# Attention and two mixture-of-experts layers on one core: routing in three parts, another order at the last slot and for the first weight transfers

## The diff under test

Five things are changed.

1. **Routing in parts.** The tiles are put in the order in which their scores come (GATE_ORDER) and cut into three parts of 9, 4 and 4 tiles (`PARTS`). The best expert, the counts and the place are worked out for part 0 in steps 248 to 252 and for part 1 in steps 253 and 254, and only part 2 behind the last step. The gate tiles of the third batch come three steps earlier.
2. **The last four tiles** are transposed into four PSUM banks, copied by ACT and DVE in turn to `x2e`, and multiplied then.
3. **Two tables.** The token table is made first (24 columns), and the gather waits for it alone. The weight table (48 columns) follows. The number of the slot and of the place are worked out apart. The first expert's split is put behind `routed`, and the rows' low part after its second quarter.
4. **The last slot.** The output products of slot end-1 are cut in halves with the hidden transposes of `end` between them. `end` has its own tiles `end_hsTh`, `end_hsTl` and its own PSUM bank, and its registers are loaded ahead of the loop.
5. **Start.** All 8 chunks of w1[0] are asked for at once on SP's queue (chunks 3 to 7 into space of w2's high parts), two of them no longer on ACT's queue, and the direct transfers and stores follow.

```diff
+        x2e, _ = place("x2e", [P, J, BANK], F32, h_at)
-        w1raw_more, _ = place("w1raw_more", [P, BANK], F32, h_at + 4 * 4 * BANK + 4 * 3 * D)
+        w1raw_more, _ = place("w1raw_more", [P, CF, BANK], F32, w2_at)
-        GATE_AT = {STEPS - XS + (b + 1) * CF + 3 + j: b * J + j for b in range(B - 1) for j in range(J)}
+        GATE_AT = {STEPS - XS + (b + 1) * CF + (3 if b + 2 < B else 0) + j: b * J + j for b in range(B - 1) for j in range(J)}
+        PARTS = [(0, 2 * J + 1), (2 * J + 1, 3 * J + 1), (3 * J + 1, NT)]
+        LAST = STEPS - XS + (B - 1) * CF
...
+            def ranks(part):
+                a, b = PARTS[part]
+                pe.wait_ge(onehot_ready, part + 1)
+                o = PS[:, 1, a * E:b * E]
+                mm(o, lower[:, :], onehot[:, a:b, :].rearrange("p t e -> p (t e)"), start=True, stop=False)
+                mm(o, ones[:, :], ahead[:, a:b, :].rearrange("p t e -> p (t e)"), start=False, stop=True).then_inc(ranks_done, 1)
...
+                if i == LAST + 1:
+                    pe.wait_ge(onehot_ready, 1)
...
+            for j in range(J):
+                t = XT - J + j
+                pe.wait_ge(acc_done, (E - 1) * XT + t + 1)
+                for c in range(CD):
+                    last = tr(PS[:, 4 + j, c * P:(c + 1) * P], acc[:, t, c * P:(c + 1) * P], ident[:, :])
+                last.then_inc(x2e_done, 1)
...
+                last = mm(PS[:, 6, 0:SLOTS], place_tok[:, t, :], in_slot[:, t, :], start=(t == 0), stop=(t == NT - 1))
+            last.then_inc(table_done, 1)
+            pe.wait_ge(weights_ready, 1)
+            for t in range(NT):
+                last = mm(PS[:, 7, 0:2 * SLOTS], place_lo[:, t, :], place_v[:, t, :, :], start=(t == 0), stop=(t == NT - 1))
             last.then_inc(table_done, 1)
...
+            slot_hidden(end, end_load)
+            pe.wait_ge(split2_lo, next_load * 4 + 4)
+            pe.wait_ge(hsT_lo, end)
+            pe.wait_ge(ys_ready, end - 1)
+            slot_sums(next_load, range(CF // 2), hsTh, hsTl, 5)
             slot_hidden_transposes(end)
-            slot_output(end, load)
+            slot_sums(next_load, range(CF // 2, CF), hsTh, hsTl, 5).then_inc(slot_done, 1)
+            pe.wait_ge(split2_lo, end_load * 4 + 4)
+            pe.wait_ge(hsT_lo, end + 1)
+            slot_sums(end_load, range(CF), end_hsTh, end_hsTl, 6).then_inc(slot_done, 1)
...
+                if i == LAST:
+                    dve.wait_ge(pool_made, MADE_ALL)
+                    link(V.tensor_scalar(ahead[:, 0, :], first_score[:, :], 0.0, None, ALU.mult))
+                    scores(0)
+                    counts_ahead(0)
+                if i == LAST + 3:
+                    places(0)
+                if i == LAST + 4:
+                    lanes(0)
+                if i == LAST + 5:
+                    scores(1)
+                    counts_ahead(1)
+                if i == STEPS - 2:
+                    places(1)
```

More of the change, by code:

```diff
@@ L965, in _ @@
                     gate_transposes()
+                if i == STEPS - 2:
+                    late = PARTS[2][0]
+                    pe.wait_ge(onehot_ready, 2)
+                    mm(PS[:, 2, late * E:(NT + 1) * E].rearrange("p (t e) -> p t e", e=E), ones[:, :],
+                       ahead[:, late, :].unsqueeze(1).to_broadcast([P, J + 1, E]), start=True, stop=False)
+                    ranks(1)
                 for fc in states_out_at(i):
@@ L1028, in _ @@
-            mm(PS[:, 1, 0:NT * E], ones[:, :], flat, start=True, stop=True).then_inc(counts_done, 1)
-            mm(PS[:, 0, 0:NT * E], lower[:, :], flat, start=True, stop=False)
-            for t in range(NT - 1):
-                later = NT - 1 - t
-                last = mm(PS[:, 0, (t + 1) * E:NT * E].rearrange("p (t e) -> p t e", e=E), ones[:, :],
-                          onehot[:, t, :].unsqueeze(1).to_broadcast([P, later, E]), start=False, stop=(t == NT - 2))
-            last.then_inc(counts_done, 1)
@@ new lines, in _ @@
+            for j in range(J):
+                k = NT - J + j
+                pe.wait_ge(x2e_ready[j], 1)
+                for c in range(CD):
+                    last = mm(PS[:, 3, k * 2 * E:(k + 1) * 2 * E], x2e[:, j, c * P:(c + 1) * P], gw2[:, c, :],
+                              start=(c == 0), stop=(c == CD - 1))
+                last.then_inc(lg2_done, 1)
+            pe.wait_ge(onehot_ready, 3)
+            mm(PS[:, 2, late * E:NT * E], lower[:, :], onehot[:, late:NT, :].rearrange("p t e -> p (t e)"), start=False, stop=False)
@@ new lines, in _ @@
+            for t in range(late, NT):
+                last = mm(PS[:, 2, (t + 1) * E:(NT + 1) * E].rearrange("p (t e) -> p t e", e=E), ones[:, :],
+                          onehot[:, t, :].unsqueeze(1).to_broadcast([P, NT - t, E]), start=False, stop=(t == NT - 1))
+            last.then_inc(ranks_done, 1)
+            for t in range(NT):
+                if t == 0:
+                    pe.wait_ge(places_ready, 1)
+                if t == late:
+                    pe.wait_ge(places_ready, 2)
+                last = mm(PS[:, 6, 0:SLOTS], place_tok[:, t, :], in_slot[:, t, :], start=(t == 0), stop=(t == NT - 1))
@@ L1054, in slot_hidden @@
             def slot_hidden(s, load):
-                pe.wait_ge(split1_lo, load * 4 + 4)
+                first = isinstance(s, int) and s == 0
+                if not first:
+                    pe.wait_ge(split1_lo, load * 4 + 4)
                 pe.wait_ge(xgT_lo, s + 1)
-                if not (isinstance(s, int) and s == 0):
+                if not first:
                     pe.wait_ge(hs_ready, s)
@@ L1061, in slot_hidden @@
                 for c in range(CD):
+                    if first:
+                        pe.wait_ge(split1_lo, load * 4 + (c + 1))
                     for half in range(2):
@@ L1468, in _ @@
             relu_h(end)
-            high_hsT(end)
+            high_hsT(end, end_hsTh)
         @block.vector
@@ new lines, in counts_ahead, with place_ranks @@
+            def counts_ahead(part):
+                a, b = PARTS[part]
+                for t in range(a + 1, b + 1):
+                    ins = V.tensor_tensor(ahead[:, t, :], ahead[:, t - 1, :].bitcast(F32), picked[:, t - 1, :], ALU.add)
+                    if t < b:
+                        link(ins)
+                    else:
+                        ins.then_inc(onehot_ready, 1)
+            def place_ranks(part):
+                a, b = PARTS[part]
+                n = b - a
+                dve.wait_ge(ranks_done, part + 1)
+                link(V.tensor_tensor(work[:, a:b, :], PS[:, 2 if part == 2 else 1, a * E:b * E].rearrange("p (t e) -> p t e", t=n), picked[:, a:b, :], ALU.mult))
+                link(V.reduce_sum(r_s[:, 5, a:b], work[:, a:b, :], AX.X))
+                link(V.tensor_copy(r_i[:, a:b], r_s[:, 5, a:b]))
+                link(V.tensor_scalar(r_j[:, a:b], r_i[:, a:b], 7, None, ALU.logical_shift_right))
+                link(V.tensor_copy(pick[:, a:b, E], r_j[:, a:b]))
+                link(V.scalar_tensor_tensor(out=r_s[:, 7, a:b], in0=pick[:, a:b, E], scalar=-float(P), in1=r_s[:, 5, a:b],
+                                            op0=ALU.mult, op1=ALU.add))
@@ new lines, in place_tokens, with places, lanes @@
+            def place_tokens(part):
+                for t in range(*PARTS[part]):
+                    last = V.tensor_scalar(place_tok[:, t, :], iota_q[:, :], r_s[:, 7, t:t + 1], tok_id[:, t:t + 1],
+                                           ALU.is_equal, ALU.mult)
+                return last
+            def places(part):
+                place_ranks(part)
+                link(place_tokens(part))
+            def lanes(part):
+                a, b = PARTS[part][0], PARTS[part][1] if part == 0 else NT
+                return V.tensor_scalar(place_lo[:, a:b, :], place_tok[:, a:b, :].bitcast(F32), 0.0, None, ALU.is_gt)
```

241 lines of the change are left out of this document (122 added, 119 removed).

## The program it belongs to

```python
x = attn_out.transpose(0, 2, 1, 3).reshape(B * S, H * D)      # 2304 x 512
# first layer: every expert on every row, P from softmax and 8 rounds of row/column scaling
for e in range(E):
    h = np.maximum(x @ w1[e], 0.0); out += P[:, e:e + 1] * (h @ w2[e])
# second layer
logits = x @ w_gate; e_idx = np.argmax(logits, axis=1)
gate_w = softmax(logits)[arange(N), e_idx]
eom = 1.0 / (1.0 + np.exp(-(x @ w_output_gate)))
for e in range(E):
    mask = e_idx == e
    out[mask] = gate_w[mask, None] * eom[mask, e, None] * (np.maximum(x[mask] @ w1[e], 0.0) @ w2[e])
```

## Baseline

| | |
|---|---|
| median of 3 runs | 1589.41 us (1587.93 to 1589.81) |
| profiled execution, its own time | 1587.42 us |
| span in the profile | 1585.7 us |
| PE busy | 1537.2 us (97%) |
| DVE, ACT busy | 665.1 us (42%), 493.1 us (31%) |

### Profiler output for the unedited kernel

The page is one execution under the profiler, slowest core; times in us unless marked ns, Lnnn a source line. Parts: engine busy times, 40 slices in busy tenths (PEclk is TensorE's granted clock), DMA queues, the critical chain, the costliest instruction groups (busy, mean ns, idle before and its releaser), DMA issues.

```text
span 1585.7 us, 20540 instructions
## 1 busy us (share of the span) xinstructions
PE 1537.2 (97%) x7280; PEld 1253.9 (79%) x7281; DVE 665.1 (42%) x1065; ACT 493.1 (31%) x827; POOL 59.2 (4%) x81
## 2 busy tenths in 40 slices
PE   6999999999999999999999999999999977999996
PEld 4878778888888888888888888888888866888885
DVE  6555654345333433443343345333422235635221
ACT  5543352224222322332232224222312231534211
POOL 2000000000000000000000000000000001111110
PEclk9999999999999999999999999999999987999998
DMA  8601252223412422232222222312211233533110
GB/s 255 182 17 33 68 185 94 67 67 113 122 59 80 122 78 67 74 113 67 67 93 94 67 67 93 116 51 85 77 29 32 85 133 141 185 109 139 40 46 11
DMA packets 97268, 143.57 MB, mean 91 GB/s; under 512 B 16608, under 2 KB 50400, under 8 KB 97184
## 3 DMA queue, kind: packets, MB, share of 16 engines
q1 hardware_dynamic: 92192, 128.55, 25.5%
q0 software_dynamic: 4160, 12.85, 2.6%
q10 hardware_dynamic: 832, 1.05, 0.2%
HBM read 98.88 MB, written 43.25 MB: 90 GB/s over the span
## 4 chain that ended last, share of the span: by engine, by line
PE 94%; DVE 2%; DMA 1%; issue 1%; ACT 1%; SPq 0%; DVEq 0%; POOL 0%; ACTq 0%; POOLq 0%
PE PS L904 15%; PE PS L905 14%; PE PS L906 14%; PE PS L887 7%; PE PS L889 7%; PE PS L888 7%; PE PS L674 3%; PE PS L1066 2%; PE PS L1089 2%; PE PS L1067 2%; PE PS L1068 2%; PE PS L1091 2%; PE PS L1090 2%; PE PS L1076 1%; PE PS L663 1%; PE PS L946 1%
## 5 line engine op out<-in xcount | busy, mean ns | idle before, releaser
L1566 DVE SCALAR_TENSOR_TENSOR hTl<-PS,hTh 128x512 fp32r<-128x512 f32 x256 | 177.0, 691 | 586.2 <-ACT hTh L1228 586.1
L904 PE MATMUL PS<-w2h,hTh 128*128 128x512 f32 x1024 | 405.1, 396 | 0.0
L906 PE MATMUL PS<-w2h,hTl 128*128 128x512 f32 x1024 | 398.9, 390 | 0.0
L905 PE MATMUL PS<-w2l,hTh 128*128 128x512 f32 x1024 | 398.9, 390 | 0.0
L1228 ACT ACTIVATE hTh<-PS 128x512 fp32r<-128x512 f32 x256 | 153.0, 598 | 686.3 <-PE PS L889 686.3
L904 PEld LDWEIGHTS PS<-w2h,hTh 128*128 128x128 f32 x1024 | 192.2, 188 | 50.1 <-issue 10.5
L906 PEld LDWEIGHTS PS<-w2h,hTl 128*128 128x128 f32 x1024 | 192.2, 188 | 40.8
L905 PEld LDWEIGHTS PS<-w2l,hTh 128*128 128x128 f32 x1024 | 192.4, 188 | 38.1
L887 PE MATMUL PS<-aTh,swh 128*128 128x512 f32 x512 | 201.6, 394 | 6.1 <-DVE swl L1562 3.2
L889 PE MATMUL PS<-aTh,swl 128*128 128x512 f32 x512 | 199.8, 390 | 0.0
L888 PE MATMUL PS<-aTl,swh 128*128 128x512 f32 x512 | 199.8, 390 | 0.0
(11 more groups left out here) (235 smaller groups left out, 1571.6 us busy)
## 6 DMA issues: line engine op xcount, KB each, us to landing
sw_rows<-swout SPq DMA_DIRECT2D x124, 256.0 KB, 3.6
swraw<-sw_rows SPq DMA_DIRECT2D x496, 64.0 KB, 2.2
raw<-in_moe_w SPq DMA_DIRECT2D x10, 2048.0 KB
w1raw<-in_moe_w SPq DMA_DIRECT2D x70, 256.0 KB, 4.0
w2raw<-in_moe_w SPq DMA_DIRECT2D x64, 256.0 KB, 3.3
x_rows<-acc SPq DMA_DIRECT2D x16, 256.0 KB, 2.7
x_in<-in_x POOLq DMA_DIRECT2D x12, 256.0 KB, 5.4
sw_rows<-first_out SPq DMA_DIRECT2D x4, 256.0 KB, 3.8
```

Of the source, the lines that this page charges most:

```text
L904: mm(PS[:, 4 + j, :], hTh[:, i % 2, ts], w2h[:, fc, :], start=(fc == 0), stop=False)
L905: mm(PS[:, 4 + j, :], hTh[:, i % 2, ts], w2l[:, fc, :], start=False, stop=False)
L906: last = mm(PS[:, 4 + j, :], hTl[:, i % 2, ts], w2h[:, fc, :], start=False, stop=(fc == CF - 1))
L1566: V.scalar_tensor_tensor(out=hTl[:, i % 2, :], in0=PS[:, 0, :], scalar=0.0, in1=hTh[:, i % 2, :].bitcast(F32), op0=ALU.max, op1=ALU.subtra ...
```

## Measured

Run time went down by 0.92%.

| | before | after |
|---|---|---|
| median | 1589.53 us (1587.93 to 1589.81, 4 runs) | 1574.37 us (1574.23 to 1575.64, 4 runs) |
| profiled execution / span | 1587.42 / 1585.7 us | 1574.23 / 1572.5 us |

The ratio is 0.9908, interval 0.9893 to 0.9924. The prediction said 1576.5 us, from a sum of 12.4 us. The medians differ by 15.2 us, the two profiled executions by 13.2. Most of the 2.0 us between these two comes from the kernel before, three of whose four runs lie at 1589.4 to 1589.8: in three later series of 15 to 21 runs its median is 1587.8 to 1588.1.

What follows compares the result with a forecast made beforehand. PE was busy 97% of the span, so gains lay where the chain leaves it: start 1.2, routing 6.5 (0.6 us of small matmuls inside), last slot 4.7, together 12.4 us. Forecast 1576.5 us, range 1572 to 1581.5.

Steps and rivals of the forecast that it cites:

- The start, 1.2 us: Program start: asking for all w1[0] chunks at once removes both ACT waits; PE's start at 39.92 comes 1.2 us earlier.
- the second wait: At the start, ACT's 0.59 us wait for the last chunk of w1[0]; claimed to count in full.
- the first: At the start, ACT's 1.22 us wait for an earlier w1[0] chunk; claimed to be worth about 0.6 us.
- Last expert's steps: Steps 248 to 254: DVE's idle time covers the added routing work; PE's five small matmuls cost 0.6 us.
- the 10.1: Steps 248 to 254: the whole price, 10.1 us, if DVE's idle time failed to cover the routing work.
- The routing, 6.5 us: From the last step to slot 0: slot 0 starts 6.7 us sooner, 0.2 lost at slot 1; DVE is late, not the gather.
- The scores start: Behind the last step: DVE starts on the last scores at 1294.65 instead of 1296.42, 1.8 us gained.
- that stretch: Slot 0's stretch at 1.2 GHz, 4.9 us: left as long; a third more or less is worth 0.8 us.
- The last slot, 4.7 us: Last slot: halved products remove the 2.7 us stall and the clock's fall; scaling starts 4.7 us sooner.
- the 2.0 us for the slow products: Last slot: 24 products behind the stall take 5.45 us instead of 7.47 when the clock doesn't fall.
- The register loads, 0: Loop entry and exit: some 0.6 us could go at the exit; taken as nothing, as the entry must hide three loads.
- the 2.0 us by which the median before lay above its profiled execution: Whole kernel: median before 2.0 us above its profiled execution; carried over to give 1577.0, with 1576.5 said.

Runs made afterwards that it cites:

- The chunk alone ahead of the stores: Kernel before with only the last chunk of w1[0] asked for ahead of the eight stores of the states' products: 1589.14 us, ratio 1.0002.
- the kernel with the parts moved out: Changed kernel with DVE's and PE's routing instructions of parts 0 and 1 put behind the last step's scores: 1586.66 us, ratio 0.9992 to before.
- the routing alone: Changed kernel with the start and the last slot put back to those of the kernel before: 1580.44 us, ratio 0.9952 to before.
- the kernel with the loads put back: Changed kernel with the last slot's register loads behind the loop, as before: 1574.47 us, ratio 0.9913 to before.
- stall filled: Kernel before with 11 unused products added behind the last slot's hidden transposes, where PE waits: 1587.54 us, ratio 0.9993.
- the start alone: Kernel before with only the start's new order of transfers (item 5): 1586.99 us, ratio 0.999.
- last slot alone: Kernel before with only the last slot's new order (item 4), register loads left behind the loop: 1584.04 us, ratio 0.9979.
- loads in slot 2: Changed kernel with the last slot's three register loads moved into slot 2, behind its hidden products: 1572.73 us, ratio 0.9904 to before.
- weight table first: Changed kernel with the weight table made before the token table and the gather waiting for both: 1581.49 us, ratio 0.9959 to before.
- both edits: Changed kernel with register loads in slot 2 and the rows' low part ahead of the first split's second quarter: 1572.91 us, ratio 0.9904 to before.

## Looking back

### Why the prediction was right

**The start, 1.2 us: measured 1.24, for another reason.** The step that gave the second wait its full 0.59 us and the first half of 1.22 was wrong in its split. The chunk alone ahead of the stores gave nothing clear of the spread, and a new wait for a direct transfer. The gain comes with the order as a whole; which part of it carries it was not tested. It begins earlier than I looked: PE's gap ahead of the first hidden tile is 2.37 us instead of 3.23 (2.34 to 2.37 in the eight kernels with the new start, 3.23 to 4.12 in the four with the old one). From PE's transposes L645 (L656 after) to the third hidden tile it takes 17.31 us before and 15.91 after; over four kernels with the old start 17.0 to 17.5, over eight with the new one 15.0 to 16.3. That is 1.5 us in the mean.

**Last expert's steps: covered, as forecast, in step 248 by luck.** I gave that step the 4.77 us of cover of a step with a gate tile. It has 3.28, as the kernel with the parts moved out shows: the step has the tile's transposes but no scores yet, and a split of `sw` (0.68 us) as well. Its routing work took 3.3, and DVE was free 0.03 us before ACT. A little more there would have held up a split; whether PE would have waited for it, no run shows. The work in the steps measures 12.1 us of DVE (3.3 in step 248, then 3.75, 0.75, 1.9 and 2.4). My items add up to 11.4, and the 10.1 that I gave as the price without cover is wrong as a sum of them. The item that was mis-sized most is nine tiles of `place_tok`, 2.40 us instead of 1.8. Without cover it is 13.2 us, since a wait for PE's counts comes on top. PE paid 0.6 us for five small matmuls, the forecast's number. The Trainium skill, VectorE: DVE Perf Modes, section on the TRN2 errata, says that each instruction with a source in SBUF pays a fixed cost, and many small tiles pay it many times. The traces agree: 8 columns take 0.17 us, 136 take 0.30. Cutting the routing in parts makes more such instructions, and without cover the way from the scores to slot 0 is 8 us longer than in the kernel before (31.8 against 23.8), which leaves next to nothing of the other edits' gain. It did not decide here, because DVE was idle.

**The routing, 6.5 us: measured 6.6.** The two rows of the table give 7.0 up to slot 0 (1.68 and 5.29), and 0.4 of that was won in the dense steps, where ACT's wait for a chunk of w1 near 202 us is 1.82 us instead of 2.10. I forecast 6.7 up to slot 0 and 0.2 lost at slot 1, which didn't come. The table starts 6.08 us after DVE (forecast 6.0), `src_row` comes at 1303.42, and DVE's half of the first split is last, as written. The scores start gave 1.3 instead of 1.8, as its 32 small matmuls took 3.5 us in the chain of waits, not 3.2.

**Slot 0 itself: not in the sum.** Its products and the slot's end took 0.9 us less, because fewer of them ran at 1.2 GHz: 7 of the 24 against 11 before, with a mean granted clock of 0.81 against 0.71. I had left that stretch as long as it was, and named up to 0.8 us for it. The change can't claim the 0.9 for sure: the routing alone has 12 such products and the kernel with the loads put back 14.

**The last slot, 4.7 us: measured 4.26.** The mechanism holds: stall gone, clock 1.00. The low part is there 3.4 us behind the start of the transposes, 0.25 us before PE starts the product that reads it, and in the kernel before PE started 0.27 us behind it. So the halves fit with nothing to spare. The term that was too large is the 2.0 us for the slow products. I had taken 5.45 us for 24 products at full clock, which runs to the start of the next product, where the 7.47 run to the scaling; to the scaling it is 5.88 (stall filled), which leaves 1.6. **The register loads, 0:** 1.43 gained at the exit, 1.18 lost ahead of slot 3. I had argued that PE's queue would hide the three loads behind the transposes. It does not, and it does when they stand inside slot 2.

**The median.** Profiled executions: 13.2 us gained, 12.4 forecast. Medians: 15.2 here, 13.4 to 14.2 in later runs of the changed kernel and the one with its loads put back. The runs of the kernel before lie between 1586 and 1591 us, the changed kernel's between 1572.6 and 1575.6. I had carried over the 2.0 us by which the median before lay above its profiled execution, all but half a microsecond of it. That distance came from a few high runs: it is 0.4 to 0.7 us in the later series, and 0.14 after. Of the 2.1 us by which 1576.5 misses the median, 1.4 are this and 0.8 the sum.

### What to carry to other kernels

Short instructions are cheap only under an engine's idle time: the same routing work cost 0.6 us inside the dense steps and 13 us behind them, so find the cover first, then cut the work so that its early part fits there. When one of several waits of an engine is removed, look for the one that comes next: at the start one chunk moved gave nothing that the runs can tell, the whole order 1.5 us. A stall costs more than its length where the clock falls behind it (2.7 us and 1.6 more at the last slot), and register loads cost their time where they stand ahead of a loop, and not behind products that are already queued.

### What was not expected of the hardware

- Three register loads on PE cost 1.1 to 1.2 us ahead of the loop and nothing behind the 24 hidden products of slot 2.
- The first slot's hidden products, with the four transposes behind them, took 7.6 us in the changed kernel, 8.5 before, 8.9 with the start alone and 9.1 with the loads put back, all by how many of them ran at the granted clock of 0.5. The same program text in that slot gives 1.5 us of difference. What sets the length of the stretch stays open.
- The distance from slot to slot in the loop is 12.25 us in the profiles of some kernels (before, start alone, last slot alone, stall filled, loads put back, loads in slot 2, weight table first) and 12.29 in those of others (the changed kernel both times, with both edits, routing alone, parts late), some 0.7 us for the whole loop. It isn't the loop's text: the kernel before has 12.25, and with one transfer moved at the start of the program, and the same loop, 12.29. The cause stays open, and whoever compares two kernels of this kind to half a microsecond has to look at it.
